# Attention with two expert layers: first tiles routed 1.3 steps sooner, their five slots begun one step sooner, queries split three heads sooner

## What was changed

The routing of the first three tiles has its own start, `PICK_AT`, at step 30.7 (it was `RANKS_AT - 4` = 32); the ranks, the sum of tokens and the first slot move from steps 36, 39 and 41 to 35, 38 and 40. The third tile is transposed at step 32, not 33. GpSimd splits tile `t + 2`'s queries after the mask of head `8t + 5`, where it split them before the mask of head `8t + 8`; the second tile is split before the loop, behind `add_both(0)`.

```diff
-        RANKS_AT, TOKENS_AT, A_START, A_STEP, SPREAD = 36, 39, 41, 7, 5
+        PICK_AT, RANKS_AT, TOKENS_AT, A_START, A_STEP, SPREAD = 30.7, 35, 38, 40, 7, 5
...
         def x_at(p):
 
-            return next((t for t in range(T - 1) if p == t * H + (18, 18, 17, 22, 22, 22, 22, 18)[t]), None)
+            return next((t for t in range(T - 1) if p == t * H + (18, 18, 16, 22, 22, 22, 22, 18)[t]), None)
...
             work_beside = beside()
             add_both(0)
+            split_q(1)
             for g in range(-2, HEADS - 2):
                 if g % 2 == 0:
                     take_high(g // 2 + 1)
@@
                     if g % 2 == 1:
                         add_both(1)
                     continue
-                if g % H == 0 and g // H + 1 < T:
-                    split_q(g // H + 1)
                 mask(g)
+                if g % H == 5 and g // H + 2 < T:
+                    split_q(g // H + 2)
                 if g % 2 == 1 and g // 2 + 2 < HEADS // 2:
                     add_both(g // 2 + 2)
...
             def beside():
-                yield from clock.until(RANKS_AT - 4)
+                yield from clock.until(PICK_AT)
                 yield from pick(GA, 0, TB, 1)
-                yield from clock.until(RANKS_AT - 2.4)
+                yield from clock.until(PICK_AT + 1.5)
                 yield from place(GA, 1, clock.until(TOKENS_AT - 2))
```

## What the kernel has to compute

```python
def _attn_ref(q, k, v):                      # (2, 8, 576, 64) each
    scores = scale * np.matmul(q, k.transpose(0, 1, 3, 2))
    kth = np.partition(scores, -top_k, axis=-1)[..., -top_k:-top_k + 1]   # top_k = 32
    scores = np.where(scores >= kth, scores, -1000000000.0)
    scores = scores - np.max(scores, axis=-1, keepdims=True)
    attn = np.exp(scores)
    attn = attn / (np.sum(attn, axis=-1, keepdims=True) + 1e-09)
    return np.matmul(attn, v)
...
def _moe_ref(x, modality_id, w_gate, modality_bias, w1, w2):   # x (1152, 512), 8 experts, hidden 1024
    logits = x @ w_gate + modality_bias[modality_id]
    e_idx = np.argmax(logits, axis=1)
    ...                                      # gate_w: the softmax probability of the chosen expert
    for e in range(E):
        mask = e_idx == e
        h = np.maximum(x[mask] @ w1[e], 0.0)
        out[mask] = gate_w[mask, None] * (h @ w2[e])
...
def _moe2_ref(x, domain_probs, w1, w2):      # 4 experts, hidden 1024
    p = domain_probs / (domain_probs.sum(-1, keepdims=True) + 1e-09)
    for e in range(E):
        out += p[:, e:e + 1] * (np.maximum(x @ w1[e], 0.0) @ w2[e])
```

## Where the time went without the edit

| what | value |
|---|---|
| time, median of 3 runs | 895.86 us (893.16 to 897.07) |
| the profiled execution's own time | 892.3 us |
| its span | 890.6 us |
| busy PE, DVE, ACT, POOL | 834.0, 536.5, 375.2, 271.4 us |
| chain that ended last, by engine | PE 56%, DVE 32%, issue 7%, POOL 3% |
| eight down products of an early slot (PE L1802) in that chain | 5.69 us at 334.11, 3.44 us at 342.63 |

### Profiler output for the unedited kernel

One profiled execution on the slowest core, in us unless ns is written; L12 is line 12 of the kernel. 1 busy time (PEld: TensorE's weight loads), 2 busy tenths in 40 slices (PEclk: granted clock), 3 DMA queues, 4 the chain that ended last, 5 costly groups with the idle time before them and its releaser, 6 DMA issues.

```text
span 890.6 us, 13778 instructions
## 1 busy us (share of the span) xinstructions
PE 834.0 (94%) x4764; PEld 694.9 (78%) x4764; DVE 536.5 (60%) x1479; ACT 375.2 (42%) x689; POOL 271.4 (30%) x237
## 2 busy tenths in 40 slices
PE   6789998669999989889999999999999999999998
PEld 5678877556666665757777999899898999899886
DVE  5999999999999998862663533342141422332111
ACT  4676767547676775532745222122030312122010
POOL 4676757547566577423111300000000000000000
PEclk8698999968999998999999999999999999999999
DMA  9420000062444653137480700211010200000001
GB/s 197 113 97 24 13 13 24 2 214 84 133 152 130 238 178 106 37 121 283 154 296 28 272 1 1 95 56 40 1 56 40 94 0 0 0 0 0 35 24 47
DMA packets 58036, 75.61 MB, mean 85 GB/s; under 512 B 33840, under 2 KB 33840, under 8 KB 57968
## 3 DMA queue, kind: packets, MB, share of 16 engines
q1 hardware_dynamic: 52592, 62.98, 21.6%
q0 software_dynamic: 3296, 11.27, 3.8%
q10 hardware_dynamic: 2080, 0.52, 0.3%
HBM read 63.49 MB, written 11.27 MB: 84 GB/s over the span
## 4 chain that ended last, share of the span: by engine, by line
PE 56%; DVE 32%; issue 7%; POOL 3%; DMA 1%; SPq 1%; ACT 0%; DVEq 0%; POOLq 0%; ACTq 0%
PE bank L1642 17%; PE bank L1644 17%; PE bank L1643 17%; DVE tops L1186 14%; DVE high_left L1190 9%; DVE pair_low L1190 3%; PE bank L1637 1%; PE bank L1802 1%; DMA w_raw<-in_moe_w_dram 1%; POOL att L708 1%; POOL pair_low L701 1%; DVE w2l L1466 1%; DVE pair_high L1176 1%; DVE tops L1229 1%; PE bank L1703 1%
## 5 line engine op out<-in xcount | busy, mean ns | idle before, releaser
L1642 PE MATMUL bank<-xT,w1h 128*128 128x384 f32 x384 | 128.7, 335 | 0.8 <-issue 0.8
L1093 ACT ACTIVATE hT<-bank 128x384 fp32r<-128x384 f32 x96 | 46.9, 492 | 194.7 <-PE bank L1644 194.7
L1579 DVE SCALAR_TENSOR_TENSOR hT<-bank,hT 128x384 fp32r<-128x384 f32 x96 | 52.9, 557 | 126.0 <-ACT hT L1093 125.6
L1644 PE MATMUL bank<-xT,w1h 128*128 128x384 f32 x384 | 128.4, 334 | 0.0
L1643 PE MATMUL bank<-xT,w1l 128*128 128x384 f32 x384 | 128.3, 334 | 0.0
L1644 PE MATMUL bank<-w2l,hT 128*128 128x512 f32 x288 | 112.2, 390 | 0.0
L1643 PE MATMUL bank<-w2h,hT 128*128 128x512 f32 x288 | 112.2, 390 | 0.0
L1642 PE MATMUL bank<-w2h,hT 128*128 128x512 f32 x288 | 112.1, 389 | 0.0
L708 POOL TENSOR_TENSOR att<-ex,sc 128x576 f32<-128x576 f32 x70 | 99.5, 1436 | 34.3 <-ACT sc L871 34.2
L1703 PEld LDWEIGHTS bank<-v_one,attT 128*128 128x128 f32 (+1 forms) x800 | 85.8, 190 | 11.6 <-issue 8.1
L1703 PE MATMUL bank<-v_one,attT 128*128 128x65 f32 (+1 forms) x800 | 93.2, 276 | 1.7 <-ACT av L890 1.4
(11 more groups left out here) (285 smaller groups left out, 1591.4 us busy)
## 6 DMA issues: line engine op xcount, KB each, us to landing
w_raw<-in_moe_w_dram SPq DMA_DIRECT2D x92, 512.0 KB, 5.5
q_raw<-in_q_dram SPq DMA_DIRECT2D x18, 128.0 KB, 3.1
v_one<-in_v_dram SPq DMA_DIRECT2D x18, 128.0 KB, 3.3
out_dram<-x_tok SPq DMA_DIRECT2D x9, 256.0 KB, 2.0
y_dram<-zero POOLq DMA_DIRECT2D x2, 1024.0 KB, 6.5
w_early<-in_moe_w_dram SPq DMA_DIRECT2D x4, 512.0 KB, 7.4
y_dram<-b_ys POOLq DMA_DIRECT2D x7, 256.0 KB, 4.1
k_raw<-in_k_dram SPq DMA_DIRECT2D x6, 256.0 KB, 4.0
```

Of the source, the lines that this page charges most:

```text
L1093: nc.scalar.activation(hTh(b)[:, f, :], bank[:, HB + f % 4, 0:BW], ACT.Relu).then_inc(h_high, 1)
L1579: nc.vector.scalar_tensor_tensor(out=hTl(b)[:, f, :], in0=bank[:, HB + f % 4, 0:BW], scalar=0.0, in1=f32(hTh(b)[:, f, :]), op0=ALU.max, op ...
L1642: nc.tensor.matmul(dst, high_lhs, high_rhs, start=start, stop=False)
L1644: return nc.tensor.matmul(dst, high_lhs, low_rhs, start=False, stop=stop)
```

## Timing with the edit

The kernel now needs 2.0% more time.

The kernel before took 896.47 us (893.16 to 897.33, 4 runs), the changed one 912.85 us (909.92 to 919.98, 4 runs): 1.0201 times as long, with a 95% interval of 1.0134 to 1.0268. The change costs 16 to 20 us, where plus 3 us was forecast.

The account below looks back on a forecast made before the run. VectorE was taken to bound the kernel until about 303 us, then TensorE, ScalarE and GpSimd work stretches the rounds. Terms 4.6 - 2 + 0.4 gave plus 3 us, 898.5 us, range 890 to 903.5 us.

Parts of the forecast that it names:

- The early split of the second tile: First round: GpSimd splits before its first subtraction, so pair_low is ready at about 25.5 us and VectorE idles: plus 4.6 us.
- The wait before the logits: Third tile's routing: logits asked for mid-round, when ScalarE may not yet have copied them: plus 0 to 1 us.
- the pace of 8.72 us a round: Until about 303 us: VectorE picks the 32nd score of two heads per round, one round every 8.72 us.
- The step of slot work: Crowded last stretch: one step of slot work moves to step 40, where TensorE has room: minus 2 us.
- The other query splits: Later tiles: splits move between idle places of GpSimd and gain TensorE little while VectorE leads: zero.
- The rival, that a slot's even first step would free the rounds: Two-step rounds: recovers a third of 14 us lost late, plus some shorter waits; minus 5 us, 890.5; over 0.5% faster: 0.22.

## Looking back

### Why the prediction was wrong

The prediction was plus 3 us: plus 4.6 for the early split of the second query tile, minus 2 for a step of slot work that leaves the crowded end, plus 0.4 for a wait before the logits, and nothing for the other splits. The measured change is plus 16 to 20 us. Its main cause is that work was put in front of engines before its inputs existed: each engine executes in order, so an early place is a wait with all its later work behind it. Three repairs of order and timing (the split two operations later, VectorE asking for the routing 0.8 to 1.3 steps later, four products at the end that nobody reads) took the changed kernel from 913.61 to 901.71 us. With `den`, VectorE's small sum that divides a head's result, in another form of instruction too, it was at 1.0070 times the kernel before, and with the query splits also back in their old places it was level (0.9969 times, 0.9938 to 1.0000).

The steps that failed are the minus 2 for the slots, the zero for the other splits, and what the sum left out: the wait for the ranks and the loss of round 19. The splits weigh most. The second tile's split put back alone took the changed kernel from 1.0201 or 1.0213 to 1.0143, and the others put back in the repaired kernel gave 1.0%; that is some 14 us together, an estimate, as the two were measured in different kernels. The parts do not simply add: each alone, the four cost 33 us.

**The early split of the second tile, plus 4.6: right.** VectorE idled 4.55 us before the first `pair_low`, the low halves that GpSimd makes, and nothing took it up. This part alone cost 5.9 us (1.0066 times), undone alone it gave back 5 to 6 us, and two operations later in GpSimd's order it cost nothing that can be measured (1.0012 times, 0.9989 to 1.0035).

**The wait before the logits, 0 to 1 us: mis-sized, and most of it missed.** I looked only at the logits and had VectorE stand there for up to 1 us. It stood 2.4 us there, and then 4.4 us before TensorE's ranks, which I had not considered: `place` was asked for at step 32.2, while TensorE makes the ranks at step 35, behind masks that wait for the round before. With the routing sooner and nothing else the two waits were 4.9 and 8.9 us, and the kernel took 905.2 us (1.0147 times). Of the 6.8 us the rounds 16 to 18 of the changed kernel show only 2.45, because the kernel before loses some 4.5 us there in another way: while GpSimd works, seven of the routing's small operations take 0.6 to 1.2 us each on VectorE instead of 0.2 (one does in the changed kernel). With GpSimd idle they don't: `logits` took 0.18 us in the changed kernel, and 0.99 us in these rows of the kernel before (VectorE's timeline):

```profile
161.31 0.99 DVE L1282 TENSOR_TENSOR logits<-logits,bias_t 128x24 f32<-128x24 f32 x1
...
162.55 1.11 DVE L1284 TENSOR_TENSOR a_lg_a<-logits,a_lmax 128x24 f32<-128x24 f32 x1
...
164.07 0.95 DVE L1287 SCALAR_TENSOR_TENSOR a_lg_a<-a_lg_a,ecol_less 128x24 f32<-128x24 f32 x1
```

This also bears on the pace of 8.72 us a round that the prediction took for the whole first stretch: it is that of an undisturbed round. Over the 29 rounds from 24.82 to 305.39 us the kernel before took 9.67 us a round, and 13.1 and 13.9 in the two with the routing. Asking later removed both waits and made round 18 end 3.4 us sooner; its gain in the whole time was not clear of noise.

**A term that was not in the sum: round 19, plus 3.7.** The token sum moved to step 38, so GpSimd came to the first gather 4.4 us before the token numbers. When they came it ran gather, subtraction, two masks and an addition in one row, and VectorE's `den`, an addition on 128x8 elements that fell into it, took 5.65 us instead of 0.15. The profile books this as busy time and shows no releaser. The same sum as `tensor_reduce`, with the same inputs at the same place, took 0.15 us. With ranks, token sum and slots moved alone this mend brought the kernel from 1.0125 to 1.0029 times the kernel before. In the whole change it shortened round 19 by 5.5 us, but a gain in the time was not clear of noise (1.0199 against 1.0213).

The Trainium skill, page "SBUF — State Buffer", section "SBUF: two separate sides", states that VectorE and GpSimd share one pair of ports as an exclusive lock, which a VectorE operation needs in a two-port mode or with two inputs in SBUF, and which is held for one whole instruction. This trace agrees as to which operations are hit: `tensor_scalar` and `tensor_tensor` are stretched, MAX8, MATCH_REPLACE8 and the `tensor_reduce` of `thr` (at most 461, 448 and 191 ns in the changed kernel) are not. As to how long, six of the ten `den` of the kernel before are stretched, to 0.60 to 1.23 us, and each ended within 0.04 us of the one GpSimd operation that it met, also where the next followed without a gap. Here the first of two masks ends at about 109.67 us and `den` at 109.71:

```profile
108.27 2.79 POOL L708 TENSOR_TENSOR att<-ex,sc 128x576 f32<-128x576 f32 x2 [0.15 <-ACT sc L871]
109.11 0.60 DVE L1242 TENSOR_SCALAR den<-av 128x8 f32<-128x8 f32 x1
```

In round 19 it waited through four. In all seven traces with such a `den` it had begun during the gather; why VectorE got in between two masks there and not here is open. It is no matter of `den` alone: in round 31 of the changed kernel, which is 2.3 us longer than before, the maximum `pair_high` met a gather, a mask and an addition and took five times its usual 0.75 us:

```profile
331.40 0.99 POOL L726 DMA_INDIRECT xs_raw<-x_a,a_tok_i  x1
332.14 3.66 DVE L1177 TENSOR_TENSOR pair_high<-sc 128x576 f32<-128x576 f32 x1 [0.56 <-ACT sc L854]
```

**The step of slot work, minus 2: wrong in sign.** With ranks, token sum and slots a step sooner and nothing else, the kernel took 902.03 us, 11 us more (1.0125 times), and most of that is round 19, above. One step of slot work did leave the end. But TensorE had nothing in its place: it idled 2.30 us for a mask, its granted clock went from 1.00 to 0.50, the lower of its levels (1.2 GHz), and six down products took 4.16 us where they take 2.74. From the last threshold to `row_hot`, the second routing's table, it was 17.3 us, against 14.7 before. Four products that nobody reads, put into that idle time, brought the same stretch back to 14.5 us. The page "TensorE: Matmul & The Clock Gate" of the Trainium skill, section "What's actually happening", has the clock follow how busy TensorE was shortly before, which the 2.30 us of idle time ahead of the fall agree with. A gain in the whole time from these four products is not shown: with the new `den` the medians were 894.45 us without and 894.54 with them. Nor is one from the sooner slots: with both mends they were at 1.0002 times the kernel before (0.9977 to 1.0028), where the kernel before with the new `den` is at 0.9975 (0.9960 to 0.9990). So the prediction's price, products per step times their duration, was not what a step is worth: where TensorE waits for masks, work taken from it became idle time. (The price was high too: 16 products at 3.44 to 5.69 us for eight are 1.0 to 1.6 us a step over 7 steps, before the transposes, an estimate; the prediction had 1.5 to 2.5.)

**The other query splits, zero: wrong.** Alone they cost 0.30% (1.0009 to 1.0051). In the kernel with the three repairs and the new `den` they cost 1.0%: put back, it went from 1.0070 to 0.9969 times the kernel before (0.8% by the medians). I had looked at where GpSimd is idle, not at what it waits for there and what stands behind. One such place in the changed kernel, where VectorE then waits 2.04 us for the low halves:

```profile
260.15 1.27 POOL L645 TENSOR_TENSOR q_raw<-q_raw,q_high 128x512 f32<-128x512 f32 x1 [0.63 <-ACT q_high L830]
261.38 1.42 POOL L695 TENSOR_TENSOR pair_low<-sc 128x576 int32<-128x576 int32 x1
262.87 1.40 POOL L701 TENSOR_TENSOR pair_low<-pair_low,pair_high 128x576 int32<-128x576 int32 x1
264.30 0.82 DVE L1187 MAX8 tops<-pair_low 128x8 f32<-128x288 f32 x2 [2.04 <-POOL pair_low L701]
```

**The rival, that a slot's even first step would free the rounds:** slots moved one step the other way, also to even steps, changed the rounds 20 to 31 by 1.5 us at most and in no steady direction. The place in the two-step rounds is not what counts.

What stays open: the changed kernel adds 3.5 us in the rounds 20 to 36, of which the two places above (2.04 us in round 25, 2.3 us in round 31) are seen and the rest, gains among it, is not; the 1.6 us of the rounds 2 to 15 were not followed to single instructions. How the waits overlap, so that taking away the two of the routing did not show in the time, is open too.

### What to carry to other kernels

Before an operation is moved earlier in an engine's order, look up when its last input is made, and price not the move but what stands behind it on that engine; the same early split cost 5.9 us in one place and nothing two operations later. Do not credit work taken from a full stretch of TensorE before it is clear what it does instead: idle time there can also lower its clock, as the 2.30 us here did. And when a small VectorE operation shows microseconds of busy time, compare its longest with its shortest duration and look at what GpSimd does at the time: another form of the same sum may be free of it, as `tensor_reduce` was here.

### What was unexpected of the hardware

- `tensor_scalar` on 128x8 float32 elements took 0.15 to 5.66 us, and its long cases ended with an operation of GpSimd; `tensor_reduce` on the same elements took 0.144 to 0.164 us in every case. The swap alone made the kernel before 0.25% faster (0.9960 to 0.9990 times).
- In round 19 `den` was stretched over four GpSimd operations of 1.4 us, one behind another; elsewhere, also inside such a row, it ended with the one operation that it met (0.40 to 1.24 us). No run here shows what decides between the two.
- An indirect gather of one slot took about 7 us from issue (200.90 us) to the first transpose that waited for it (207.96 us), in the kernel with the first gather one head later; that is longer than a step and a half.
